# Attention: each of the transposed q and k leaves PSUM in one ScalarE copy across two banks instead of two copies

## The edit

The copy of q, and that of k, reads both banks in one instruction and waits until both halves are transposed. `turn_out` counts two copies a pair of heads instead of four, and all who wait on it are renumbered; TensorE therefore writes either bank again only after the whole copy.

```diff
@@ -238,6 +238,7 @@
         bank = [psum[:, i, :] for i in range(8)]
 
         ps_turn = bank[0:2]
+        ps_turn2 = psum[:, 0:2, :]
         ps_s = bank[2:4]
         ps_s2 = psum[:, 2:4, :]
         ps_pT = bank[4:6]
@@ -383,9 +384,6 @@
             return ap.bitcast(F32)
 
 
-        def half_view(t):
-            return t[:, 0:HALF * ROWS].rearrange("p (c n) -> p c n", c=HALF)
-
         def blocks_of(t):
 
             s, r = divmod(t, 2)
@@ -547,7 +545,7 @@
                 src, dst = ((qT, qd), (kT, kd))[m]
                 v4 = src[par][:, 0:S].rearrange("p (g j) -> p g j", j=FACTOR)
 
-                pool.wait_ge(turn_out, 4 * i + 2 * m + 2)
+                pool.wait_ge(turn_out, 2 * i + m + 1)
                 at_least(pool, scored_d, i - 1)
                 n = 4 * i + 2 * m
                 pool.tensor_tensor(half_sum[:, :, :], v4[:, :, 0:2], v4[:, :, 2:4], ALU.add).then_inc(pool_step, 1)
@@ -678,14 +676,14 @@
                 _, _, hi, _, src = piece_ff(n)
                 act.activation(hi, src, ACT.Copy).then_inc(split_hi, 1)
 
-            def turn_copy(i, hf):
-
-                act.wait_ge(turned, 4 * i + hf + 1)
+            def turn_copy(i, m):
+
+                act.wait_ge(turned, 4 * i + 2 * m + 2)
                 at_least(act, scored_l, i - 1)
                 at_least(act, qd_done, 2 * i - 2)
-                dst = (qT if hf < 2 else kT)[i % 2][:, 0:S].rearrange("p (n j) -> p j n", j=TILES)
-                j0 = HALF * (hf % 2)
-                act.activation(dst[:, j0:j0 + HALF, :], half_view(ps_turn[hf % 2]), ACT.Copy).then_inc(turn_out, 1)
+                dst = (qT, kT)[m][i % 2][:, 0:S].rearrange("p (n h c) -> p h c n", h=2, c=HALF)
+                act.activation(dst, ps_turn2[:, :, 0:HALF * ROWS].rearrange("p h (c n) -> p h c n", c=HALF), ACT.Copy)\
+                    .then_inc(turn_out, 1)
 
             def exp_local(i):
 
@@ -726,7 +724,6 @@
             for i in range(-2, LAST):
                 if i + 2 < PAIR_ALL:
                     turn_copy(i + 2, 0)
-                    turn_copy(i + 2, 1)
                 if i >= 1:
                     xd_copy(i - 1)
                 if 0 <= i < PAIR_ALL:
@@ -735,8 +732,7 @@
                 if 0 <= i + 1 < PAIR_ALL:
                     exp_local(i + 1)
                 if i + 2 < PAIR_ALL:
-                    turn_copy(i + 2, 2)
-                    turn_copy(i + 2, 3)
+                    turn_copy(i + 2, 1)
                 if i + 1 == PIECE_AT_PAIR[0] - 2:
                     load_piece(0)
                 if 0 <= i < PAIR_ALL:
@@ -1160,7 +1156,7 @@
                 if hf == 0:
                     pe.wait_ge(qk_in[par], 64 * (i // 2 + 1))
 
-                at_least(pe, turn_out, 4 * i + hf - 1)
+                at_least(pe, turn_out, 2 * i + hf // 2)
                 src = (q_nat if hf < 2 else k_nat)[par]
                 for j in range(HALF):
                     ins = pe.transpose(ps_turn[hf % 2][:, j * ROWS:(j + 1) * ROWS],
@@ -1173,7 +1169,7 @@
 
             def score_local(i):
                 par = i % 2
-                pe.wait_ge(turn_out, 4 * i + 4)
+                pe.wait_ge(turn_out, 2 * i + 2)
                 keep_warm(WARM_PAIR)
                 at_least(pe, shift_d, i)
                 for h in range(2):
```

## The program it belongs to

```python
B, H, S, D = 4, 8, 576, 64; factor = 4; Sd = S // factor
# coarse part: mean of each 4 rows of q, k, v, then softmax attention
q_d = q.reshape(B, H, Sd, factor, D).mean(axis=3)    # k_d, v_d alike
out_up = np.repeat(sm_attn(q_d, k_d, v_d), factor, axis=2)
# local part: |row - column| < 4
scores = scale * np.matmul(q, k.transpose(0, 1, 3, 2))
scores = np.where(mask, scores, -1000000000.0)
attn = softmax(scores)
x = out_up + np.matmul(attn, v)
x = _moe_ref(x)      # h = x @ w_in; (h * cos(h)) @ w_out
return _moe2_ref(x)  # 8 experts, top 1, relu
```

## The kernel as it stood

| What | Value |
|---|---|
| Time, median of 3 runs | 899.24 us (897.65 to 899.8) |
| Time of the profiled execution | 900.04 us |
| Its span | 898.3 us |
| PE busy over the span | 834.7 us (93%) |
| DVE busy | 541.5 us (60%) |
| ACT busy | 400.2 us (45%) |
| POOL busy | 329.2 us (37%) |

### Profiler output for the unedited kernel

How to read it: one execution, slowest core, us unless ns; L and a number is a source line. 1 busy time by engine, 2 the same in 40 slices (tenths; PEclk the granted TensorE clock), 3 DMA queues, 4 the chain that set the end, 5 groups by cost and what they waited for, 6 DMA issues and landing times.

```text
span 898.3 us, 16557 instructions
## 1 busy us (share of the span) xinstructions
PE 834.7 (93%) x5933; PEld 717.5 (80%) x5934; DVE 541.5 (60%) x835; ACT 400.2 (45%) x686; POOL 329.2 (37%) x440
## 2 busy tenths in 40 slices
PE   6898888999999999999999999717999999999996
PEld 5777667899999999998998998516888888888884
DVE  3879887985575576566566556394362543625621
ACT  4767665654334344343433433234252553525521
POOL 6888894333243333334334324111221212212121
PEclk9989889999999999999999999857999999999998
DMA  9999951410000000000000300325552625426110
GB/s 168 197 181 192 185 123 45 132 46 36 1 2 14 23 1 0 35 0 0 35 0 0 130 1 1 128 77 198 182 175 82 231 82 183 167 85 226 37 44 32
DMA packets 86722, 78.04 MB, mean 87 GB/s; under 512 B 64014, under 2 KB 64014, under 8 KB 86672
## 3 DMA queue, kind: packets, MB, share of 16 engines
q1 hardware_dynamic: 80544, 62.39, 25.5%
q0 software_dynamic: 3680, 11.02, 3.6%
q10 hardware_dynamic: 2448, 3.97, 1.5%
HBM read 67.91 MB, written 10.49 MB: 87 GB/s over the span
## 4 chain that ended last, share of the span: by engine, by line
PE 81%; DVE 12%; ACT 3%; issue 2%; DMA 1%; POOL 1%; SPq 0%; POOLq 0%; DVEq 0%
PE psum L1299 22%; PE psum L1386 14%; PE psum L1403 14%; PE psum L1284 7%; PE psum L1286 7%; PE psum L1285 7%; PE psum L1395 2%; PE psum L1314 2%; DVE sum_l L904 1%; PE psum L1374 1%; DVE probs L900 1%; ACT probs L694 1%; DVE probs_d L914 1%; DVE max_l L897 1%; PE psum L1308 1%
## 5 line engine op out<-in xcount | busy, mean ns | idle before, releaser
L1299 PE MATMUL psum<-w_out,g_hi 128*128 128x512 f32 x576 | 181.3, 395 | 2.0 <-POOL g_lo L604 2.0
L602 POOL TENSOR_SCALAR g_hi<-turns 128x384 fp32r<-128x384 f32 x96 | 54.0, 563 | 265.1 <-DVE turns L971 262.6
L763 ACT ACTIVATE angle<-angle 128x384 f32<-128x384 f32 x96 | 50.5, 526 | 218.5 <-DVE angle L966 218.5
L1284 PE MATMUL psum<-x_hi,w_in 128*128 128x384 f32 x384 | 132.3, 344 | 2.6 <-DVE turns L971 1.5
L1286 PE MATMUL psum<-x_hi,w_in 128*128 128x384 f32 x384 | 129.9, 338 | 0.0
L1285 PE MATMUL psum<-x_lo,w_in 128*128 (+1 forms) x384 | 128.5, 335 | 0.0
L1299 PEld LDWEIGHTS psum<-w_out,g_hi 128*128 128x128 f32 x576 | 107.1, 188 | 20.6 <-POOL g_lo L604 2.9
L971 DVE TENSOR_TENSOR turns<-angle,psum 128x384 f32<-128x384 f32 x96 | 53.2, 554 | 105.5 <-ACT angle L765 104.5
L1386 PE MATMUL psum<-w,xg_hi 128*128 128x512 f32 x352 | 113.3, 403 | 1.4 <-DVE xg_lo L1103 1.4
L1403 PE MATMUL psum<-w,hT_hi 128*128 128x512 f32 x352 | 114.0, 405 | 0.0
L1299 PE MATMUL psum<-w_out,g_lo 128*128 128x512 f32 x288 | 113.7, 395 | 0.0
(11 more groups left out here) (159 smaller groups left out, 1343.2 us busy)
## 6 DMA issues: line engine op xcount, KB each, us to landing
raw_e<-in_moe_w_dram SPq DMA_DIRECT2D x64, 512.0 KB, 5.6
q_nat<-in_q_dram SPq DMA_DIRECT2D x32, 144.0 KB, 4.4
v_grp<-in_v_dram SPq DMA_DIRECT2D x16, 288.0 KB
x_rows<-x SPq DMA_DIRECT2D x18, 256.0 KB, 2.1
v_win<-in_v_dram SPq DMA_DIRECT2D x64, 70.0 KB
k_nat<-in_k_dram SPq DMA_DIRECT2D x30, 144.0 KB, 4.7
raw<-in_moe_w_out_dram SPq DMA_DIRECT2D x6, 512.0 KB, 3.5
raw<-in_moe_w_in_dram ACTq DMA_DIRECT2D x5, 512.0 KB, 5.7
```

The source lines that it names most:

```text
L602: pool.tensor_scalar(g_hi[r][:, :], turns[r][:, :], 1.0, 1.0, ALU.mult, ALU.mult).then_inc(ghi_done, 1)
L763: act.activation(angle[r][:, :], angle[r][:, :], ACT.Abs).then_inc(act_step, 1)
L1284: pe.matmul(ps_h[r][:, 0:BT], w_in[:, 0, k, cut], hi, start=k == 0, stop=False)
L1299: ins = pe.matmul(ps_acc[t][:, :], g[r][:, cut], w_out[:, f, a, :], start=f == 0 and g is g_hi and a == 0, stop=f == FC - 1 and g is g_lo)
```

## Measured

Run time stayed within half a per cent, up by 0.24%.

The kernel after takes 901.23 us (median of 20 runs, 899.06 to 905.52), the kernel before, run beside it, 899.58 us (20 runs, 897.54 to 900.52). The medians lie 1.65 us apart. The ratio is 1.0024, with a 95% interval of 1.0015 to 1.0034: slower by about 0.24%, which is 2.2 us. The runs after also spread wider, 6.5 us in place of 3.0.

The account below looks back on a forecast made before the run. The prediction took attention to be bound mostly by VectorE's alternation with ScalarE's two exps, about 7.7 us a pair of heads. Of about 3 us saved on ScalarE it counted 0.5 on the path: 899.2 - 0.5 = 898.7 us, range 895.8 to 901.6.

Parts of the forecast that it names:

- the forecast gain of 0.5 us: Whole kernel: a gain counted on the path, taking 899.2 us to 898.7 us.
- the transposes may wait for the whole copy because other work stands between: Attention, TensorE: transposes of the next q or k wait for the whole copy, with other work in between.
- a merged copy saves 0.1 us, about 3 us of ScalarE over the kernel: Attention, ScalarE's q and k copies: one merged takes about 1.1 us against 1.23 for two; 0.2 us saved a pair.
- the copies are off the path: Attention: k and q copies have slack; a later start costs up to about 0.4 us where TensorE is late, elsewhere nearly nothing.
- 0 to 1 us gained on the path: Whole kernel: little of ScalarE's saving of about 3 us lies on the path; 0.5 us was taken off.
- the strongest way to end slower: Attention: coarser hand-over idles TensorE before transposes, two more pairs fall to half clock, about 902 us; slower by over 0.3%: 0.14.
- two more: Attention: two more pairs of heads at half clock, each about 9.2 us in place of 7.7, 1.5 us a pair.

## Review

### Why the prediction was wrong

The prediction was 898.7 us, with 68% for no change beyond 0.3%. The kernel went from 899.58 to 901.23 us (medians; ratio 1.0024, 1.0015 to 1.0034, which is 2.2 us). The median lies within the range of 895.8 to 901.6 us, and the ratio within 0.3%, but the forecast gain of 0.5 us was a loss. The step that failed is that the transposes may wait for the whole copy because other work stands between: in the first pairs none does.

**The cause.** The loss comes from the coarser hand-over of the first two pairs of heads, where the pipeline is empty. q of pair 0, k of pair 0 and q of pair 1 pass through the same two PSUM banks, one behind the other. In halves, copy and transposes overlap, and the second q started 2.82 us behind the first; merged, TensorE stood idle 1.26 and 1.36 us for the whole copies, and it started 4.06 us behind. The first maximum of VectorE started at 14.64 in place of 12.95 us, the granted clock from 9 to 15 us being 0.50 in place of 0.73. With only pairs 0 and 1 in halves and the other 14 merged, the kernel took 898.66 us, at a ratio of 0.9991 to before; with only pairs 0 and 1 merged it took 901.67 us, at 1.0028. These intervals do not overlap. In halves throughout, but with the waits of the change, the second q started 4.28 us behind the first as well, so the waits and not the wide instruction hold up the start; the kernel took 902.38 us, at 1.0021, with an interval that reaches 1.0000. With everything merged, but k of pair 0 sent through two other banks, it took 900.13 us, at 1.0001 (0.9985 to 1.0017). In the traces of whole kernels, and in those of before and after cut behind attention, the first maximum came 8.28 to 8.51 us behind the first transposes wherever the first pairs were merged or waited as if merged (6.95 with the gaps filled), and 5.43 to 6.70 us behind them in the kernels that kept the halves there or used the other banks. How the late start becomes a late end is not shown.

**Step: a merged copy saves 0.1 us, about 3 us of ScalarE over the kernel. Wrong.** It saved nothing: the k copies took 17.2 us from 20 to 144 us as 28 halves and 17.2 us as 14 whole ones. The step took a fixed part per instruction from contiguous copies of 384 and 576 elements and put it on strided ones that run back to back. The strided ones cost 1.76 ns an element by their two sizes, not 1.0, and what they have of a fixed part lies under the next copy. The mean of one half, 725 ns against 614 ns of busy time each, said that consecutive copies overlap, and could have warned. The Trainium skill, page "Perfetto Trace Analysis", section "Optimizing Scalar/DVE Operations", gives about 51 ns of engine time per ScalarE instruction on PSUM, and says that grouping can help if the engine is saturated. By that, 32 fewer would give back an estimated 1.6 us of ScalarE. The busy time here shows none of it for these copies, and the measurement decides.

**Step: the copies are off the path, and behind a whole copy the transposes find other work in between, so that the later start costs nearly nothing. Right for the running pipeline, wrong for the start.** It was argued from waits between 20 and 144 us, and the start was left out of them. There TensorE's next work is exactly what the copy holds back, for 1.26 and 1.36 us. In the running pipeline it held: 14 merged pairs cost nothing that could be measured.

**Step: 0 to 1 us gained on the path. Wrong in sign.** Without a gain of ScalarE there was nothing to set against the start. Ended behind attention, with its output stored, the kernels of before and after took 162.6 and 164.71 us, so a loss of 2.1 us arises without the later stages. In the traces of the whole kernels the later stages have a part in it: after was 0.23 us late at the first copy of the first feed-forward stage (144.32 against 144.09 us), 1.72 us at that of the second (619.35 against 617.63) and 2.0 us at the end.

**Step: the strongest way to end slower is TensorE idle in front of the transposes, with more time at half clock, about 902 us. Partly right.** The idle time came, though in the first pairs and not in steady ones, and from 9 to 15 us the granted clock was 0.50, where the kernel before had 0.73. The Trainium skill, page "TensorE: Matmul & The Clock Gate", section "What's actually happening", says that a TensorE at rest is throttled and activity releases it; the trace agrees so far: with the gaps filled by spare products the clock was 1.00 there, and the first maximum started 1.34 us earlier than after the change. That kernel still took 901.47 us, at a ratio of 1.0045 (1.0029 to 1.0061) to before. In its trace it was 3.10 us ahead of the kernel after when the first feed-forward stage began, and 1.04 us when the second began. Ended behind attention, the filled kernel took 163.07 us, 1.6 us below after, with runs from 160.34 to 165.55 us. So how much of the loss is the wait itself and how much the clock behind it is not settled, nor what takes the lead away in the whole kernel. That the 902 us of this step lie so near the 901.23 measured is in part luck, since in the traces two pairs began over 9 us behind the one before them after the change, against three without it, and not two more.

### What to carry to other kernels

Before two copies that alternate between two PSUM banks are merged into one, look for the place where the producer has nothing else to do, above all the first iterations: there the halves are a double buffer. Merge in the running part and keep the halves at the start, or give the first tiles banks of their own. Here the first two pairs in halves and the rest merged took 898.66 us, which is no gain over before that is clear of noise, so it pays only where the merge itself does. And take what one instruction less saves from the busy time of instructions of the same shape in a row, not from the mean of one.

### What the runs showed of the hardware

- Two strided copies of 128x288 from PSUM cost ScalarE as much as one of 128x576 across two banks: 17.2 us for 28 and for 14. Between queued copies of this kind no fixed cost was seen. One alone took 725 ns and the wide one 1232, so an element cost 1.76 ns, against 1.0 ns in the contiguous copies of 384 and 576 elements (488 and 681 ns).
- A higher clock at the start was no gain at the end by itself. With the gaps filled, the granted clock went from 0.50 to 1.00 from 9 to 15 us, and was 0.67 from 15 to 24 us, where it had been 0.76 after the change. Falls of the clock moved between the traces (0.62 before and 0.81 after from 93 to 102 us), so a single trace of this kernel is no measure of an effect of 2 us.
- A lead at the end of attention need not reach the end of the kernel: that of the filled kernel over after shrank from 3.10 to 1.04 us by the start of the second feed-forward stage, and the 0.23 us between before and after grew to 1.72.
